# Attention loop of two turns written out as one row of 96 steps, and the slot and probability lists moved in runs

### What is the reference?

```python
# attention, per head h
scores = q @ k.T / sqrt(64)
x = (scores * where(i >= j, gamma[h] ** (i - j), 0)) @ v          # then heads side by side: (4, 576, 512)
# experts, token after token
logits = x @ w_gate; gate = sigmoid(x @ w_local)
e = argmax(logits[s]) if s == 0 or gate[s] < 0.5 else previous e
y[s] = softmax(logits[s])[e] * (relu(x[s] @ w1[e]) @ w2[e])       # 512 -> 1024 -> 512
# gated layer, per batch
h = relu(y @ w_in); u, v = h[:, :512], h[:, 512:]
v = (v - mean) / sqrt(var + 1e-6)
out = (u * (w_spatial @ v + b_spatial[:, None])) @ w_out
```

### Which lines change?

It does two things. The loop over `i` is written out on each of the five engines, as one list of 96 steps (`STEPS`). So on TensorE the scores of steps 48 and 49, and on VectorE the mask of step 48, now come ahead of the last steps of the first half, as at every other step.

The lists are turned on TensorE: the slots (as floats) and the probabilities go from 96 x 24 to 24 x 96 into PSUM, are copied to `lists_sb` and stored with one DMA, 48 runs of 96 floats. They are read back in runs of up to 128 floats (`lists_tok`), by 5 DMAs in place of 10 of single elements, and TensorE turns them again after the second tile; VectorE copies them out to `slot_of` and `prob_of`, whose layouts are now [P, NJ, B]. The diff, without the semaphores' declarations and the changed index in two uses of these tables:

```diff
@@ -121,8 +121,7 @@
     y_slots = nc.dram_tensor("y_slots", (TILES * P, D), F32, kind="Internal").ap()
     SURE = T // P
     no_rows = nc.inline_tensor(np.zeros((P, D), np.float32), name="no_rows").ap()
-    pos_list = nc.dram_tensor("pos_list", (T,), I32, kind="Internal").ap()
-    prob_list = nc.dram_tensor("prob_list", (T,), F32, kind="Internal").ap()
+    lists = nc.dram_tensor("lists", (2, T), F32, kind="Internal").ap()
 
 
     base = -(-(nc.sbuf_usable_end - nc.sbuf_bytes_remaining) // 64) * 64
@@ -148,8 +147,10 @@
     live_stores = place("live_stores", [1, 1], I32)
     r_posi = place("slots_sb", [C, NT], I32)
     r_prob = place("probs_sb", [C, NT], F32)
-    slot_of = place("slot_of", [P, B, NJ], I32)
-    prob_of = place("prob_of", [P, B, NJ], F32)
+    slot_of = place("slot_of", [P, NJ, B], I32)
+    prob_of = place("prob_of", [P, NJ, B], F32)
+    lists_sb = place("lists_sb", [NT, 2, C], F32)
+    lists_tok = place("lists_tok", [NJ * B, 2, P], F32)
     slot_now = place("slot_now", [P, NJ], I32)
     b_rows = place("b_rows", [P, S], F32)
     zero = place("zero", [P, 1], F32)
...
@@ -372,6 +376,8 @@
         def pair(i, b2, hp):
             return (2 * i + b2) * HP + hp
 
+        STEPS = [(i, b2, hp, c) for i in range(B // 2) for b2 in range(2) for hp in range(HP) for c in range(NC)]
+
         def hold(eng):
 
 
@@ -409,7 +415,7 @@
         @block.sync
         def _(sp):
             sp.dma_start(consts[:, 0:DECAYS - P], consts_dram[:, P:DECAYS]).then_inc(decays_in, 16)
-            with sp.Fori(0, B // 2) as i:
+            for i in range(B // 2):
                 for half in range(2):
                     for hp in range(HP):
                         n = (2 * i + half) * HP + hp
@@ -434,15 +440,13 @@
                         sp.dma_start(stage[:, hp, :].rearrange("p (k f) -> p k f", k=src.shape[1]), src).then_inc(stage_in[hp], 16)
 
             sp.dma_start(b_rows[:, :], b_spatial.rearrange("(a s) -> a s", a=1).broadcast_to([P, S])).then_inc(bias_in, 16)
-            sp.wait_ge(probs_done, 1)
-            sp.dma_start(pos_list.rearrange("(t p) -> p t", p=C), r_posi[:, :], allow_slow_non_contiguous=True).then_inc(lists_out, 16)
-            sp.dma_start(prob_list.rearrange("(t p) -> p t", p=C), r_prob[:, :], allow_slow_non_contiguous=True).then_inc(lists_out, 16)
-            sp.wait_ge(lists_out, 32)
-            for dst, src in ((slot_of, pos_list), (prob_of, prob_list)):
-                rows = src.rearrange("(b s) -> b s", b=B)
-                for j in range(NJ):
-                    sp.dma_start(dst[0:ROWS[j], :, j], rows[:, j * P:j * P + ROWS[j]].rearrange("b p -> p b"),
-                                 allow_slow_non_contiguous=True).then_inc(lists_in, 16)
+            sp.wait_ge(lists_ready, 1)
+            sp.dma_start(lists.rearrange("a (t p) -> t a p", p=C), lists_sb[:, :, :]).then_inc(lists_out, 16)
+            sp.wait_ge(lists_out, 16)
+            sp.wait_ge(slots_now, 1)
+            for j in range(NJ):
+                sp.dma_start(lists_tok[j * B:(j + 1) * B, :, 0:ROWS[j]],
+                             lists.rearrange("a (b s) -> b a s", b=B)[:, :, j * P:j * P + ROWS[j]]).then_inc(lists_in, 16)
 
             for t in range(SURE, TILES):
                 sp.dma_start(y_slots[t * P:(t + 1) * P, :], no_rows).then_inc(y_filled, 16)
@@ -479,11 +483,11 @@
             pool.sem_inc(split_done, HP)
             pool.sem_inc(k_scaled, 2)
 
-            nc.gpsimd.memset(slot_of[ROWS[-1]:P, :, NJ - 1:NJ], 0).then_inc(slots_now, 1)
+            nc.gpsimd.memset(lists_tok[:, :, :], 0.0).then_inc(slots_now, 1)
             pool.wait_ge(slots_now, 1)
             pool.wait_ge(zeroed, 1)
             pool.wait_ge(decays_in, 16)
-            with pool.Fori(0, B // 2) as i:
+            for i in range(B // 2):
                 for half in range(2):
                     for hp in range(HP):
                         n = (2 * i + half) * HP + hp
@@ -562,7 +566,7 @@
                 split_4(m)
 
             def slots_of(b):
-                nc.gpsimd.tensor_copy(slot_now[:, :].rearrange("p (a j) -> p a j", a=1), slot_of[:, ds(b, 1), :]).then_inc(slots_now, 1)
+                nc.gpsimd.tensor_copy(slot_now[:, :].rearrange("p (j a) -> p j a", a=1), slot_of[:, :, ds(b, 1)]).then_inc(slots_now, 1)
                 pool.wait_ge(slots_now, b + 2)
                 hold(pool)
 
...
@@ -653,19 +657,17 @@
                     pe.wait_ge(gate_in, 64)
                 nc.tensor.matmul(turn_ps, x_turned[:, k, :], ident_gate[:, hp, :]).then_inc(turned, 1)
 
-            with pe.Fori(0, B // 2) as i:
-                steps = [(b2, hp, c) for b2 in range(2) for hp in range(HP) for c in range(NC)]
-                scores(i, *steps[0])
-                scores(i, *steps[1])
-                for m, (b2, hp, c) in enumerate(steps):
-                    if m + 2 < len(steps):
-                        scores(i, *steps[m + 2])
-                    if c < NC - 1:
-                        state_of(i, b2, hp, c)
-                    output(i, b2, hp, c)
-                    if m:
-                        turn_and_logits(i, *steps[m - 1])
-                turn_and_logits(i, *steps[-1])
+            scores(*STEPS[0])
+            scores(*STEPS[1])
+            for m, (i, b2, hp, c) in enumerate(STEPS):
+                if m + 2 < len(STEPS):
+                    scores(*STEPS[m + 2])
+                if c < NC - 1:
+                    state_of(i, b2, hp, c)
+                output(i, b2, hp, c)
+                if m:
+                    turn_and_logits(*STEPS[m - 1])
+            turn_and_logits(*STEPS[-1])
 
             pe.wait_ge(consts_in, 16)
 
@@ -687,6 +689,7 @@
 
             assert T <= 4096
             pe.wait_ge(tile_tok, 1)
+            nc.tensor.transpose(ps[0:NT, 6, 0:C], r_pos[:, :], ident[0:C, 0:C])
             for t in range(NT):
                 if t < NT_DVE:
                     pe.wait_ge(lane_hot, t + 1)
@@ -697,6 +700,8 @@
             mm.then_inc(pe_step, 1)
             pe.wait_ge(routed_code, 5)
             nc.tensor.transpose(ps[:, 3, 0:TILE_COLS], r_slots[:, :], ident[0:TILE_COLS, 0:TILE_COLS]).then_inc(pe_step, 1)
+            pe.wait_ge(probs_done, 1)
+            nc.tensor.transpose(ps[0:NT, 6, C:2 * C], r_prob[:, :], ident[0:C, 0:C]).then_inc(pe_step, 1)
 
 
             def passes(terms):
@@ -776,6 +781,10 @@
             turn_x(2)
             second_product(0, True)
             turn_h(1)
+            pe.wait_ge(lists_in, 16 * NJ)
+            n = NJ * B
+            nc.tensor.transpose(ps[:, 6, 0:n], lists_tok[:, 0, :], ident[0:n, 0:n])
+            nc.tensor.transpose(ps[:, 6, P:P + n], lists_tok[:, 1, :], ident[0:n, 0:n]).then_inc(lists_turned, 1)
             with pe.Fori(2, TILES - 1) as t:
                 first_product(t)
                 turn_x(t + 1)
@@ -935,24 +944,22 @@
                     act.dma_start(x_rows[ds((2 * i + b2) * S, S), hp * P:(hp + 1) * P].rearrange("(c p) d -> p c d", p=C),
                                   x_sb[:, u, :, 0:P]).then_inc(x_stored[u], 16)
 
-            with act.Fori(0, B // 2) as i:
-                steps = [(b2, hp, c) for b2 in range(2) for hp in range(HP) for c in range(NC)]
-                for m, (b2, hp, c) in enumerate(steps):
-                    n = pair(i, b2, hp)
-                    act.wait_ge(out_ready, n * NC + c + 1 + PRIME_OUT)
-
-                    act.wait_ge(turned, n * NC + c + 1)
-                    nc.scalar.copy(x_turned[:, c % 2, :], out_ps[:, c % 2, :]).then_inc(out_copied, 1)
-                    if m:
-                        rows_of(i, *steps[m - 1])
-                    if c < 2:
-
-                        act.wait_ge(stage_in[hp], 16 * (2 * i + b2 + 1))
-                        part = c * (PIECE // 2)
-                        col = (b2 * HP + hp) * PIECE + part
-                        nc.scalar.copy(w_hi[:, :, col:col + PIECE // 2][:, ds(i, 1), :].rearrange("p a w -> p (a w)"),
-                                       stage[:, hp, part:part + PIECE // 2]).then_inc(hi_done, 1)
-                rows_of(i, *steps[-1])
+            for m, (i, b2, hp, c) in enumerate(STEPS):
+                n = pair(i, b2, hp)
+                act.wait_ge(out_ready, n * NC + c + 1 + PRIME_OUT)
+
+                act.wait_ge(turned, n * NC + c + 1)
+                nc.scalar.copy(x_turned[:, c % 2, :], out_ps[:, c % 2, :]).then_inc(out_copied, 1)
+                if m:
+                    rows_of(*STEPS[m - 1])
+                if c < 2:
+
+                    act.wait_ge(stage_in[hp], 16 * (2 * i + b2 + 1))
+                    part = c * (PIECE // 2)
+                    col = (b2 * HP + hp) * PIECE + part
+                    nc.scalar.copy(w_hi[:, :, col:col + PIECE // 2][:, ds(i, 1), :].rearrange("p a w -> p (a w)"),
+                                   stage[:, hp, part:part + PIECE // 2]).then_inc(hi_done, 1)
+            rows_of(*STEPS[-1])
 
             act.wait_ge(less_ready, 1)
```

(39 more changed lines are left out.)

### What does the profiler show before the change?

The page is one execution under the profiler, slowest core; times in us unless marked ns, Lnnn a source line. Parts: engine busy times, 40 slices in busy tenths (PEclk is TensorE's granted clock), DMA queues, the critical chain, the costliest instruction groups (busy, mean ns, idle before and its releaser), DMA issues.

```text
span 729.2 us, 14483 instructions
## 1 busy us (share of the span) xinstructions
PE 669.4 (92%) x4248; PEld 549.5 (75%) x4249; DVE 282.0 (39%) x595; ACT 220.0 (30%) x505; POOL 363.3 (50%) x226
## 2 busy tenths in 40 slices
PE   2989799953999699999999999978999999999997
PEld 1667467732778588888888888856998998898895
DVE  2456456666112233222324233334375066057031
ACT  1445355420212122222222222234434244244211
POOL 2646436404355999999999998938011002000000
PEclk9999989985899899999999999988999999999999
DMA  9999959513994434334444334332102102100101
GB/s 248 271 229 264 265 136 268 147 33 29 102 345 147 133 137 151 136 131 146 144 130 142 131 130 143 92 117 68 37 19 77 36 0 79 50 0 0 65 1 66
DMA packets 69717, 88.34 MB, mean 121 GB/s; under 512 B 14592, under 2 KB 42880, under 8 KB 69568
## 3 DMA queue, kind: packets, MB, share of 16 engines
q1 hardware_dynamic: 51264, 64.40, 30.4%
q0 software_dynamic: 3472, 11.28, 6.5%
q10 hardware_dynamic: 14944, 12.24, 5.2%
HBM read 71.89 MB, written 17.84 MB: 123 GB/s over the span
## 4 chain that ended last, share of the span: by engine, by line
PE 80%; DMA 9%; issue 4%; DVE 3%; POOL 2%; ACT 1%; POOLq 0%; ACTq 0%; DVEq 0%
PE ps L721 25%; PE ps L711 24%; DMA xg<-x_rows,slot_token 5%; PE ps L654 5%; PE ps L613 4%; PE ps L624 3%; PE ps L709 2%; PE ps L712 2%; PE ps L642 2%; PE ps L755 2%; PE ps L637 2%; PE ps L718 2%; DMA consts_sb<-constants 2%; PE ps L722 2%; DMA x_rows<-x_sb 1%
## 5 line engine op out<-in xcount | busy, mean ns | idle before, releaser
L542 POOL TENSOR_TENSOR w_lo<-stage,w_hi 128x1024 f32 x48 | 115.6, 2408 | 8.0 <-POOL w_hi L540 8.0
L540 POOL TENSOR_TENSOR w_hi<-stage,zero 128x1024 f32 x48 | 92.6, 1930 | 5.6 <-issue 5.6
L711 PE MATMUL ps<-w_lo,w_hi 128*128 128x288 f32 (+2 forms) x268 | 93.0, 347 | 0.0
L496 POOL TENSOR_TENSOR q_blocks<-q_in,consts_sb 64x576 f32<-64x576 f32 x32 | 44.8, 1401 | 70.7 <-PE ps L642 57.1
L721 PE MATMUL ps<-w_lo,xt_hi 128*128 x184 | 73.8, 401 | 0.3 <-issue 0.3
L721 PE MATMUL ps<-w_lo,ht_hi 128*128 x184 | 72.3, 393 | 0.0
L711 PE MATMUL ps<-w_hi,w_lo 128*128 128x512 f32 (+2 forms) x201 | 69.9, 348 | 0.0
L711 PE MATMUL ps<-w_hi 128*128 128x512 f32 (+2 forms) x201 | 69.8, 347 | 0.0
L1258 DVE TENSOR_TENSOR xt_lo<-ps,xt_hi 128x512 fp32r<-128x512 f32 x25 | 17.3, 691 | 126.0 <-ACT xt_hi L964 116.6
L977 ACT CAST ht_hi<-ps 128x512 fp32r<-128x512 f32 x50 | 26.9, 591 | 126.8 <-PE ps L755 117.0
L721 PE MATMUL ps<-w_hi,ht_hi 128*128 x161 | 63.2, 392 | 0.0
(11 more groups left out here) (177 smaller groups left out, 1452.4 us busy)
## 6 DMA issues: line engine op xcount, KB each, us to landing
stage<-in_w SPq DMA_DIRECT2D x64, 512.0 KB
y_slots<-y_sb ACTq DMA_DIRECT2D x25, 256.0 KB
q_in<-in_q_t SPq DMA_DIRECT2D x16, 288.0 KB, 3.6
kn_in<-in_k_n SPq DMA_DIRECT2D x16, 288.0 KB, 4.5
k_in<-in_k_t SPq DMA_DIRECT2D x16, 288.0 KB, 4.8
v_in<-in_v_n SPq DMA_DIRECT2D x16, 288.0 KB, 6.1
x_rows<-x_sb ACTq DMA_DIRECT2D x16, 288.0 KB, 4.4
out<-out_sb SPq DMA_DIRECT2D x16, 256.0 KB, 2.0
```

What stands on the lines that cost most here:

```text
L496: nc.gpsimd.tensor_tensor(q_blocks[d, u, h, :].rearrange("p (c t) -> p c t", c=NC), q_in[d, u, :].rearrange("p (c t) -> p c t", c=NC), q_d ...
L540: nc.gpsimd.tensor_tensor(hi, stage[:, j % HP, :], zero[:, 0:1].broadcast_to([P, PIECE]), ALU.add).then_inc(hi_done, 1)
L542: nc.gpsimd.tensor_tensor(lo, stage[:, j % HP, :], hi.bitcast(F32), ALU.subtract).then_inc(split_done, 1)
L711: nc.tensor.matmul(to, *p, start=False, stop=False)
```

### How long did it take before?

| | before |
|---|---|
| median of 3 runs | 727.16 us (726.26 to 732.09) |
| profiled execution, its own time | 731.02 us |
| its span | 729.2 us |
| TensorE busy | 669.4 us (92%) |
| GpSimd busy | 363.3 us (50%) |
| VectorE busy | 282.0 us (39%) |
| ScalarE busy | 220.0 us (30%) |
| TensorE's mean granted clock | 0.96 |
| DMA packets under 512 B | 14592 of 69717 |

### What happened to the run time?

| | before | after |
|---|---|---|
| median, 4 runs each, same chip | 729.54 us (726.26 to 732.09) | 706.51 us (705.90 to 706.95) |
| profiled execution, its own time / span | 731.02 / 729.2 us | 706.71 / 704.9 us |
| TensorE busy | 669.4 us (92%) | 660.7 us (94%) |
| mean granted clock of TensorE | 0.96 | 0.973 |
| DMA packets under 512 B | 14592 of 69717 | 5272 of 60424 |

What follows compares the result with a forecast made beforehand. TensorE was taken to bound the kernel before and after the change. From 727.2 us the prediction took 6 for the loop's turn, 5.6 for the stop and 1.2 for the slow start: about 714 us, range 705 to 722.

Steps and rivals of the forecast that it cites:

- both mechanisms: Attention: no jump, so no hole at mid-loop; expert tiles: lists stored in 48 runs no longer block gathers and weight loads.
- The turn of the loop, forecast as 6 us: Attention, between the loop's two passes: 5.13 us of issue plus about 1 us of slow matmuls go, all on the path.
- the hole: Attention, mid-loop: 5.13 us of issue in which TensorE waits for nothing the profile shows; gone once written out.
- 1 us of slow matmuls: Attention, just behind the 5.13 us of issue: about 1 us of matmuls running slowly, taken to go with it.
- The lists, forecast as 5.6 + 1.2 us: Third expert: TensorE's 5.6 us stop goes whole, and the slow start behind it, 3.50 against 2.29 us, goes too.
- in the forecast 12 to 18 us: GpSimd, third expert's weights: splits start 12 to 18 us earlier; gain beyond the stop and slow start is off the path.
- TensorE's stop of 5.6 us ahead of the third expert: Expert tiles: TensorE waits 5.6 us for GpSimd's fourth weight piece; forecast to go whole.
- the gathers stand still: Gathers of xg, while element-wise lists are stored and read: claimed blocked, one chain piece being 17.69 us of waiting.
- The other side: Whole kernel slower, 737 us: more code to fetch and a late list read; slower by over 1% had chance 0.05.
- holes that come four times: Written-out code on five engines, twice as long to fetch while loads hold queues: 5.13 us holes four times, not once.
- The cost of the new transposes and copies: TensorE and VectorE: well under 1 us, most of it while they wait for the first gather.
- The rival's second part: Ahead of the tile loop: a late list read stops TensorE, contributing to 737 us; slower by over 1% had chance 0.05.

### Why was the prediction right, and where its sum was not?

The direction and both mechanisms were right, and 706.5 us lies near the lower end of the range of 705 to 722. The gain was forecast as 13 us and measured as 23 us against the median on the same chip. It comes in about equal parts from the loop's turn and from the lists: kernels with one of the two changes put the turn at 10 to 12 us and the lists at 9.5 to 11 us. Both terms of the forecast, 6 and 6.8 us, were too small.

**The turn of the loop, forecast as 6 us, measured as 10 to 12.** With the new lists and the loop put back on all five engines the kernel takes 718.3 us, against 706.5 us written out; with the old lists, writing out alone brings 727.8 to 717.5 us. The forecast took the hole as one piece, the 5.13 us of "issue" in which TensorE waits, and 1 us of slow matmuls behind it. In the traces the nine steps around the turn take 20.3 us before and 12.3 us after, and 21.3 us with the loop put back beside the new lists: 8 to 9 us. A kernel without a jump that keeps the loop's order, in which the steps ahead of the turn run out one after the other, takes 13.2 us and so tells the parts. The order costs 0.9 us, which the forecast left out, since its piece of the chain begins when TensorE has already begun the second half. The stop costs 4.9 us before (5.5 us with the new lists), close to the forecast's 5.13. The steps behind it cost 2.2 us (2.6 us) in place of the 1 us forecast, without a wait of TensorE: half clock lasts 6.8 us there before and 10.2 us with the loop put back, and doesn't come at the turn of the row written out.

The rest of the 10 to 12 us lies elsewhere. The spans of the trace with the loop put back and of the changed kernel's are 11.7 us apart: 9.1 us in the nine steps, less 0.5 us that the kernel with the loop is ahead before them and 0.4 us that the changed kernel gives back behind them, 0.2 us more up to the first tile, 1.5 us in the tiles up to the one in which the third expert begins (the kernel with the loop has half clock for 3.4 us there, at 206.5 us), and 2.0 us behind it. The last 2.0 us lie at the passage into the gated layer, where the four kernels that jump on ScalarE are granted half clock for 10.2 us and the four others for 6.8 us. Why was not followed up.

**What the hole is.** The forecast said that without a jump it would go, and not whose jump it was. Two engines stand still at the turn, both in "issue", without anything that the profile shows them waiting for: VectorE for 4.2 us before (4.9 us with the new lists), ScalarE for 7.0 us where VectorE doesn't hold up its work, and ScalarE then loads its function table again, 1.28 us, since that load lies inside the loop. Freeing VectorE alone leaves the hole: the kernel took 717.7 us, little better than 718.3 us with none freed, and TensorE waited 5.8 us for ScalarE two steps later. ScalarE alone was not tried; in the kernel with all engines in the loop TensorE waits 5.25 us for VectorE's mask. With VectorE and ScalarE written out, and TensorE, GpSimd and SyncE still jumping, it took 707.1 us. So the main cause of the loop's cost is the jump of these two engines. That they are without code behind it is read from the fetches: with the loop kept, two pieces of code of 8 KB come in at 82.1 and 82.4 us, after VectorE stopped at 79.4 us and before it goes on at 84.3 us, and one at 85.5 us in ScalarE's hole. The Trainium skill, Runtime: NRT & Kernel Launch, Instruction fetch mechanics, says that code is prefetched only in sequence, and that a taken branch to a target outside the engine's window of code forces a fetch before execution goes on. The traces agree at the turn: the fetches stand in the holes, and the four kernels without these two jumps have no such hole there, though the changed kernel's DMA engines too are at least 90% busy in these slices. Straight code is not wholly free of it: in the changed kernel ScalarE once stands for 1.6 us in "issue", up to 34.9 us, with a piece of code coming in at 33.1 us. How much of the hole is a wait of the fetch behind the loads stays open; a single run suggests that a part is. With an eighth of the weight loads VectorE's hole was 2.7 us in place of 4.9 us, with the DMA engines 58% busy in it in place of full; the first piece of code started 0.5 us after VectorE stopped in place of 2.7 us, and from there to its next mask it was 2.2 us in both.

**The lists, forecast as 5.6 + 1.2 us, measured as 9.5 to 11.** With the new lists alone the kernel takes 718.3 us against 727.8 us before; with the old lists put back into the changed kernel, 717.5 us against 706.5 us. The mechanism is the one forecast. 9,300 packets under 512 B are gone; while the elements are on the way the DMA engines are 91% busy and move 99 GB/s, and 362 GB/s at 92% without them, where the third expert's weights, whose loads can then start 21.5 us earlier, are part of the 362; ahead of those, in the same 8 us, the gathers move 0.50 MB beside the elements and 1.29 MB without them; the time from the first gather to the first split falls from 58.1 to 45.8 us, in the forecast 12 to 18 us; and TensorE's stop of 5.6 us ahead of the third expert is gone whole. That GpSimd gathered first and split weights only then is what made the gathers' delay reach TensorE.

The forecast also had the gathers stand still, from a piece of 17.69 us in the chain of waits; that piece is one gather's way from issue to landing, and GpSimd goes on issuing others in that time, with waits of 7.0, 3.2 and 3.6 us. The Trainium skill, DMA: Bandwidth & Descriptors, Rules for kernel authors, says that a last dimension that isn't contiguous is lowered to one descriptor per element; the packet counts agree within about 1%: 9,320 fewer under 512 B, and the two lists, written and read, are four times 2,304 elements, 9,216.

The two forecast terms together, 6.8 us, are close to what the two traces of before and after show for the stretch from the first tile to the third expert, 6.4 us. What the sum left out is what the blocked gathers do elsewhere. In the same two traces another 1.7 us lie between the attention and the first tile, since the first gathered tile is copied 5.1 us after its gather's start before and 3.6 us after it now; with the old lists put back into the changed kernel it is 4.0 us, and only 0.3 us are lost there. And with the old lists put back into the changed kernel, TensorE loses 9.0 us from the first tile to the third expert: the stop of 5.9 us, waits of 2.7 us for `ht_lo` and 2.6 us for `xt_lo`, where the changed kernel waits 3.4 us in all ahead of a tile's first matmuls, and half clock for 3.4 us at 199 us and 6.8 us at 233 us, of which the changed kernel has neither. The step of the forecast that made this term too small is that it took the stop as the only place where the lists reach the path.

**The attention ahead of the turn, not forecast.** The profiled execution of before comes to its 46th step 6.3 us after the changed kernel, but the kernel with the loop put back is 0.5 us ahead of it there, and the others lie between 0.2 us ahead and 1.4 us behind (2.9 us behind with the light loads, which start later). Part of the traces' difference is thus none of the change; the runs of before lie 6.5 us apart, from 725.6 to 732.1 us. All of it arises before the 21st step. In that trace ScalarE waits 2.2 us for a store of `x_rows` at 39 us and half clock follows for 3.4 us. What makes it late in some executions was not tried.

**The other side** was holes that come four times, since straight code is twice as long. None of that size came: behind the first steps, those of the changed kernel pass at 1.2 to 1.3 us through both halves, but for one of 2.6 us at 32.7 us, beside ScalarE's 1.6 us, and one of 1.6 us at 113.7 us. The cost of the new transposes and copies, forecast as well under 1 us, is not seen on the path: the first tile's matmuls start 23.1 us after the attention's last one, 24.8 us before. The rival's second part, TensorE stopped by a late read of the lists, didn't come either: TensorE turns them at 190.1 us, without a wait.

### What carries over to other kernels?

A hole at the turn of a hardware loop belongs to whichever engine stands in "issue" there, not to the one that waits; look at every engine's row at the turn, since several can stand side by side, and freeing one of them may then show nothing, as it did here for VectorE. Here it was enough to write out two of five engines, and the other three could keep their loop. And a few KB moved by single elements are to be priced by what else shares the DMA engines in that stretch: the table by windows shows them as a high DMA share at low GB/s.

### What did the runs show of the hardware that was not expected?

- A jump back over 48 steps of the attention cost VectorE 4.2 to 4.9 us and ScalarE 7.0 us of standing still (2.7 us for VectorE in the one run with light loads), while TensorE went on within 0.3 us (78.0 us, behind a matmul that ended at 77.7).
- ScalarE loads its function table inside the loop, 1.28 us, once in every turn (16.3 and 91.5 us before), and in the straight row once at 7.2 us, ahead of its first copy. In the kernel with VectorE alone written out it lay on the path.
- VectorE's next mask began 2.2 us after the first piece of its turn's code started to come in, in three kernels (88.25 and 90.42, 82.09 and 84.30, 83.64 and 85.87 us); what differed was the time until that piece, 2.1, 2.7 and 0.5 us.
- Two stores of 2,304 elements of 4 B, 9 KB each, landed 11.3 and 19.6 us after their issue, and held up gathers of 256 KB by 7.0 us; one store of the same data in 48 runs landed in 2.9 us.
